# Products of the identity with itself in five places of TensorE's program

## What was changed

A helper multiplies a 128x128 identity by itself `count` times into one bank; nobody reads the results. It is called in five places: 36 times ahead of the first stage's loop, 36 times ahead of the first transposes of the inverse (g = -3), 28 times after `outputs` at the last g, 64 times ahead of the barrier, and 32 times after the last chunk's `outputs` in the second stage. The first four use the float16 identity, and the fifth the float32 one (`ident`). Nothing else changes, on any engine.

```diff
+            def keep_clock(bank, count, eye):
+
+                for _ in range(count):
+                    mm(bank[:, 0:P], eye, eye, start=True, stop=True)
+
             def emit(g):
...
                 solve(outputs, g)
+                if g == LAST - 1:
+                    keep_clock(bank_t, 28, ident16[:, :])
                 solve(from_state, g + 1)
                 do(level_tt, g + 1, 5)
...
                 do(level_tt, g + 2, 2)
+                if g == -3:
+                    keep_clock(bank_z, 36, ident16[:, :])
                 do(t1_transpose, g + 3)
...
             pe.wait_ge(consts16, 3)
+            keep_clock(bank_z, 36, ident16[:, :])
             for g in range(FIRST, LAST):
...
             last = (B - 1, NCH - 1)
+            keep_clock(bank_t, 64, ident16[:, :])
             pe.drain().then_inc(a_done, 1)
...
             theta(0, 0, 3)
             outputs(*last)
+            keep_clock(banks[4], 32, ident)
             theta(0, 0, 4)
             mix_four(0)
```

## What the kernel has to compute

```python
for t in range(S):                                    # layer 1, a delta rule
    y[:, :, t] = np.einsum('bhd,bhde->bhe', q[:, :, t], state)
    v_old = np.einsum('bhde,bhd->bhe', state, kt)     # kt: normalised k
    state = state + bt * np.einsum('bhd,bhe->bhde', kt, vt - v_old)
...
theta = x @ w_theta                                   # layer 2
zr, zi = x * np.cos(theta), x * np.sin(theta)
u = x + np.einsum('ts,bsd->btd', w_tok_r, zr) + np.einsum('ts,bsd->btd', w_tok_i, zi)
x = u + np.maximum(u @ w_ch, 0.0)
...
xn = (x - mu) / np.sqrt(var + 1e-06) * g_ln           # layer 3
out = x + np.maximum(xn @ w_ch1, 0.0) @ w_ch2
```

## The kernel as it stood

| what | value |
|---|---|
| time, median of 3 (lowest to highest) | 974.13 us (973.55 to 975.75) |
| the profiled execution: its time, its span | 974.67 us, 972.9 us |
| TensorE busy | 894.3 us, 92% of the span |
| VectorE, ScalarE, GpSimd busy | 62%, 49%, 52% |
| mean granted TensorE clock | 0.984 |
| granted clock, 52 to 56 us and 375 to 380 us | 0.50 |
| granted clock, 395 to 400 us and 405 to 410 us | 0.50, 1.00 |

### Its profile

One profiled execution on the slowest core, in us unless ns is written; L12 is line 12 of the kernel. 1 busy time (PEld: TensorE's weight loads), 2 busy tenths in 40 slices (PEclk: granted clock), 3 DMA queues, 4 the chain that ended last, 5 costly groups with the idle time before them and its releaser, 6 DMA issues.

```text
span 972.9 us, 26177 instructions
## 1 busy us (share of the span) xinstructions
PE 894.3 (92%) x10579; PEld 852.1 (88%) x10579; DVE 602.9 (62%) x941; ACT 479.1 (49%) x841; POOL 504.3 (52%) x460
## 2 busy tenths in 40 slices
PE   2689999999999987799898897989999999999998
PEld 2579989989998976799898897989999999999998
DVE  4879999989999865977629359155342333333421
ACT  3669888988898855643314224044232232222220
POOL 5779999999999842664326235232321222213110
PEclk9979999999999997799999999999999999999999
DMA  7412122212221211320200201251101101011000
GB/s 222 131 36 67 42 63 68 68 41 63 68 68 36 68 68 66 111 93 9 90 1 16 81 0 40 81 176 43 50 9 41 25 32 40 16 32 49 9 17 25
DMA packets 36529, 54.99 MB, mean 57 GB/s; under 512 B 6096, under 2 KB 32976, under 8 KB 36432
## 3 DMA queue, kind: packets, MB, share of 16 engines
q1 hardware_dynamic: 36432, 53.59, 17.3%
HBM read 39.42 MB, written 14.16 MB: 55 GB/s over the span
## 4 chain that ended last, share of the span: by engine, by line
PE 67%; DVE 14%; issue 11%; ACT 3%; POOL 3%; DMA 1%; DVEq 0%; SPq 0%; POOLq 0%; ACTq 0%
PE bank L847 11%; PE bank L849 11%; PE bank L848 11%; PE bank L787 4%; PE bank L672 3%; PE bank L707 3%; PE bank L705 3%; PE bank L693 3%; DVE r L1239 3%; PE bank L622 2%; PE bank L645 2%; PE bank L646 2%; DVE turns L1235 2%; PE bank L769 1%; DVE z L1247 1%
## 5 line engine op out<-in xcount | busy, mean ns | idle before, releaser
L1677 ACT ACTIVATE h_hi<-bank 128x384 fp32r<-128x384 f32 x96 | 47.3, 492 | 148.5 <-PE bank L849 148.5
L1364 DVE SCALAR_TENSOR_TENSOR h_lo<-bank,h_hi 128x384 fp32r<-128x384 f32 x96 | 53.3, 557 | 93.7 <-ACT h_hi L1677 93.7
L1087 DVE TENSOR_TENSOR zt<-bank,const 128x512 f16<-128x512 f32 x144 | 98.2, 682 | 11.6 <-PE bank L672 7.7
L847 PE MATMUL bank<-xn_hi,w_hi 128*128 128x384 f32 x288 | 96.4, 335 | 4.2 <-issue 2.6
L847 PE MATMUL bank<-wtok,z 128*128 128x384 f32 x288 | 97.0, 337 | 1.9 <-DVE z L1247 1.4
L1415 ACT ACTIVATE trit<-bank 128x512 f16<-128x512 f32 x144 | 85.5, 594 | 25.8 <-PE bank L707 23.9
L847 PE MATMUL bank<-h_hi,w_hi 128*128 128x384 f32 x288 | 96.3, 334 | 0.0
L849 PE MATMUL bank<-h_hi,w_lo 128*128 128x384 f32 x288 | 96.3, 334 | 0.0
L849 PE MATMUL bank<-wtok,z 128*128 128x384 f32 x288 | 96.3, 334 | 0.0
L848 PE MATMUL bank<-wtok,z 128*128 128x384 f32 x288 | 96.3, 334 | 0.0
L848 PE MATMUL bank<-h_lo,w_hi 128*128 128x384 f32 x288 | 96.3, 334 | 0.0
(11 more groups left out here) (175 smaller groups left out, 2735.4 us busy)
## 6 DMA issues: line engine op xcount, KB each, us to landing
kq<-k_tokens SPq DMA_DIRECT2D x24, 192.0 KB, 2.5
kq<-q_tokens SPq DMA_DIRECT2D x24, 192.0 KB, 3.3
vall<-v_tokens SPq DMA_DIRECT2D x4, 1152.0 KB, 7.9
vraw<-v_tokens SPq DMA_DIRECT2D x24, 192.0 KB, 3.2
x_attention<-y_t SPq DMA_DIRECT2D x24, 192.0 KB, 2.9
xn<-x_attention SPq DMA_DIRECT2D x4, 1152.0 KB, 5.8
x_second<-ut SPq DMA_DIRECT2D x24, 192.0 KB, 1.9
x<-x_second SPq DMA_DIRECT2D x8, 576.0 KB, 4.2
```

The source lines that it names most:

```text
L847: mm(dst, ah, bh, start=(start and k == 0), stop=False)
L1087: v.tensor_tensor(first_half(zt[lv], lv), compact(bank_z, lv), mask, ALU.mult).then_inc(z_sb, 1)
L1364: v.scalar_tensor_tensor(h_lo[:, f, :], banks[2 + f % 3][:, 0:TB], 0.0, h_hi[:, f, :].bitcast(F32), ALU.max, ALU.subtract).then_inc(hlo_ok, 1)
L1677: a_.activation(h_hi[:, f, :], banks[2 + f % 3][:, 0:TB], ACT.Relu).then_inc(hhi_ok, 1)
```

## Timing with the edit

About level: a run takes 0.45% more time than it did.

| | before | after |
|---|---|---|
| median of 20 executions | 974.02 us | 980.83 us |
| lowest to highest | 969.38 to 978.12 us | 972.34 to 983.82 us |
| ratio after to before, 95% interval | | 1.0045 (1.0026 to 1.0064) |
| the profiled execution: time, span | 974.67, 972.9 us | 974.94, 973.1 us |

The ratio is about 4.4 us. The medians are 6.8 us apart and the means 5.2 us (979.34 and 974.15 us), because the changed kernel's median falls into the longer of two groups. The executions of the changed kernel fall into two groups, eight from 972 to 977 us and twelve from 979 to 984 us, and the profiled one is of the shorter group. The two traces end 0.2 us apart, so they can't be compared by their ends: they have to be read stretch by stretch.

A forecast was written before the change was run, and what follows sets the result against it. The added products lie on TensorE and cost nothing only in its idle time. Terms -1.5 - 1.2 + 4.5 gave about +1.8 us, taken as +1.2 because the start may gain up to 3.4: 975.3 us, range 971.5 to 979.5.

The forecast's parts named there:

- The 32 float32 calls behind the last outputs stand in no gap, +4.5 us: Second stage, ahead of theta 4: calls take about 8.6 us, theta 4 1.6 instead of 3.1; mixing ends about 4.5 us later.
- The delay isn't given back later: Behind theta 4: VectorE's chain starts from that product, so the mixing's delay of about 4.5 us stays.
- The 28 and 64 calls around the barrier fit their waits and gain 1.2 us: Barrier: 1.6 and 3.6 us of products fit waits of 1.79 and 3.66; transposes and first theta product end about 1.2 earlier.
- The two groups of 36 calls at the start, a gain of 1.5 to 3.4 us: First stage: rate rises some five us earlier, transposes and level products up to 31 us halve: about 1.5 gained, up to 3.4.
- A way to 982 us, with the clock low through all 32 float32 calls: Second stage, strongest way to slower: calls take 13.1 us, theta 4 3.1, delay 10.5 instead of 4.5; end near 982 us.

## Review

### Why the prediction was right in its largest term and wrong in its sum

The main cause is shown. The 32 float32 calls behind the last chunk's outputs stood in no gap. They took 9.8 us of TensorE, where it had about 2 us of waits up to the end of the first mixing. In four traces of kernels without them, the stretch from the first transpose behind the barrier to the end of the longest wait of the first loop pass took 94.0 to 94.7 us (mean 94.4), and in three traces with them 98.4 to 99.4 us (mean 98.9). That is 4.5 us, and the measured ratio of 1.0045 is 4.4 us of 974.0. These calls alone made the kernel slower by 0.74% (0.50% to 0.98%), and the same calls one step earlier, in a wait of 4.5 us, by 0.14% (-0.08% to 0.36%).

The prediction was 975.3 us, 1.2 us slower, with a range up to 979.5 us and 0.45 for a change within 0.2%. Before times 1.0045 is 978.4 us, inside the range; the median of the 20 executions, 980.83 us, is 1.3 us above it. The outcome, slower by over 0.2%, had been given a chance of 0.38, less than no change. Point by point:

- **The 32 float32 calls behind the last outputs stand in no gap, +4.5 us: right.** The parts were off. The calls were put at 8.6 us and took 9.8 us, as more of them ran at half rate; all of them at full rate take 7.3 us (measured one step earlier), or 0.23 us per call, where the estimate was at least 0.22. Against that stood the next `theta` product at full rate (406.00 to 407.66 us) and the waits that fell away. The forecast's own terms, 8.6 us less 1.5 us for that product and 1.93 us of waits, add up to 5.2 and not 4.5 us: it was short by about the wait of 0.57 us, which looks to be taken off twice. That the total still met the measured 4.5 us is in part luck.
- **The delay isn't given back later: right.** With the four float16 groups kept and only the float32 calls taken out, the stretch went from 98.4 and 98.9 us to 94.0 us.
- **The 28 and 64 calls around the barrier fit their waits and gain 1.2 us: the mechanism right, the size too large.** They fitted, each group leaving 0.23 us of its wait, and the clock stayed at 1.00. The wait ahead of the fourth `theta` product ended 15.0 us behind the first transpose in all three traces with them and 15.4 to 16.4 us in four without, the 1 us forecast. At the end of the stretch only 0.5 to 0.8 us of it was left (94.5 to 94.0 us without the float32 calls, 99.4 to 98.6 us with them). VectorE was busy 19.6 of the 20 us from 390 to 410 us in the kernel before, and most of the waits there end with its work.
- **The two groups of 36 calls at the start, a gain of 1.5 to 3.4 us: this step failed, in its size.** The clock did rise earlier. In all four traces with these groups the first transposes of the inverse took 0.61 to 0.68 us, and in all four without 1.01 us. But the second group overshot its wait, and VectorE was busy without a pause from 24 to 28 us in all eight traces. By the next transposes of the inverse, at about 37 us, the lead was 0.4 us (23.4 against 23.8 us behind TensorE's first transposes of all, means of four traces each). Then it was lost in the spread. The four traces with the groups reached the barrier's transposes at 375.7, 377.3, 379.6 and 380.0 us (mean 378.1), and four without at 376.3, 376.9, 377.6 and 379.0 us (mean 377.4). The medians agree: the start groups alone gave 1.0026 (0.9996 to 1.0055), all four float16 groups 1.0024 (0.9996 to 1.0052). With nothing for the start and 0.5 to 0.8 us for the barrier, the same sum gives +3.7 to +4.0 us.
- **A way to 982 us, with the clock low through all 32 float32 calls: right in direction, wrong in mechanism.** Executions of 982 us are common, but in a trace of one (981.98 us) the calls took 9.8 us as in one of 974.94 us. The 7.1 us between them lay 4.3 us ahead of the barrier and 2.3 us behind the first loop pass, and only 0.5 us between. The terms given for this way had the same 0.6 us too little (13.1 less 1.93 is 11.2 us, and 10.5 us were stated).

The spread at the start can be seen in one row of the trace. Eight transposes of 128 columns at about 42 us took 0.61 us, at full rate, in four traces and 1.04 us, at half rate, in four, two of each with the start groups and two without. The Trainium skill, "TensorE: Matmul & The Clock Gate", Part 1, "The HAM clock gate", says that "the default state is throttled, and activity releases the throttle", and that the number of slow matmuls at the start of one and the same kernel varies between runs. The traces here agree with both: the first products ran at half rate, 0.11 us each, and the first 36 of the changed kernel took 4.02 us in one execution and 3.50 us in another. A gain of 0.4 us can't be told from that: the two traces of the kernel before differ by 2.1 us at the barrier, and the two of the changed kernel by 4.3 us.

What stays open: the float32 calls alone measured 7.2 us in their ratio (lower bound 4.9 us), while the stretch around them is 4.7 to 5.2 us longer than in three traces without any group at the barrier; the rest is not placed. Also open is why the changed kernel's executions fall into two groups. With the float32 calls alone all ten executions took 979.1 us or more, so with those calls in place, times below 979 us appeared only where the float16 groups were there too. Whether the added products make half-rate stretches in the later loop more frequent is open as well.

### What to carry to other kernels

Products that only keep TensorE's clock up are free only inside a wait, so each group is to be sized against the wait at its own place. The order of the program and a row with no idle time in front show where there is none: here 32 calls behind the outputs cost 4.5 us, and ahead of the next wait, one step earlier, about 1 us. The operand type belongs in the size, as a float32 call of 128 columns took the time of four float16 ones (0.23 and 0.056 us at full rate). A clock that rises earlier is worth little where another engine is full: the two groups at the start brought 0.4 us. A trace is one execution: before a gain of 2 or 3 us is read from it, it needs several traces of each kernel, or medians, since unaltered kernels here differed by 2 to 4 us at the same point.

### What the runs showed of the hardware beyond this

- At the start of the changed kernel's first trace the granted clock reads 1.00, but the products run at half rate: 36 float16 calls of 128 columns took 4.02 us from 7.00 us on, 0.11 us each, and the 28 at 369.29 us took 1.73 us, 0.06 us each. The Trainium skill, "TensorE: Matmul & The Clock Gate", Part 1, gives 106.7 and 55.6 ns between the starts of matmuls of 128 columns in the slow and the fast state, which the traces bear out. In the second trace of the same kernel the column reads 0.50 from 16 to 24 us, for products 0.107 us apart, and the first trace reads 1.00 for the same spacing. So the column couldn't be trusted ahead of its first change in these traces; the spacing of equal products could.
- A wait of TensorE of 2.57 us in the first loop pass was followed by a product at reduced rate in five of eight traces (0.69 us) and at full rate in three (0.44 or 0.45 us). Each stretch of the loop below full clock went with about 1.5 us more to the end ((503.9 - 499.4) / 3), two of them with 4 us in one trace.
